# Pooled attention into soft MoE: one step for each hop of a batch's softmax over tokens, and another order of work within a step

**Profile.** How to read it: one execution, slowest core, us unless ns; L and a number is a source line. 1 busy time by engine, 2 the same in 40 slices (tenths; PEclk the granted TensorE clock), 3 DMA queues, 4 the chain that set the end, 5 groups by cost and what they waited for, 6 DMA issues and landing times.

```text
span 734.7 us, 11450 instructions
## 1 busy us (share of the span) xinstructions
PE 679.3 (92%) x4272; PEld 526.5 (72%) x4272; DVE 398.2 (54%) x667; ACT 330.1 (45%) x619; POOL 103.8 (14%) x106
## 2 busy tenths in 40 slices
PE   5777987998897798899999999999999999999997
PEld 2656766777674332588888888888888888888885
DVE  5685666655553437566545545455454454544543
ACT  2465665564553111665444434444344344433442
POOL 4384643633211100000000000000000000000000
PEclk9699999988998599999999999999999999999999
DMA  9789386346306499200100001001010010100101
GB/s 335 253 299 324 126 300 231 94 141 255 116 2 229 171 427 429 119 0 1 58 0 30 29 0 58 0 18 39 0 58 0 0 57 0 42 16 0 58 0 58
DMA packets 25227, 80.35 MB, mean 109 GB/s; under 512 B 6496, under 2 KB 14688, under 8 KB 22368
## 3 DMA queue, kind: packets, MB, share of 16 engines
q1 hardware_dynamic: 25184, 79.76, 29.2%
HBM read 70.32 MB, written 9.44 MB: 109 GB/s over the span
## 4 chain that ended last, share of the span: by engine, by line
PE 73%; DVE 3%; issue 1%; ACT 1%; ACTq 0%; DVEq 0%
PE bank L1388 18%; PE bank L1390 18%; PE bank L1389 18%; PE bank L1372 4%; PE bank L1322 2%; PE bank L1197 2%; PE bank L1218 2%; PE bank L1343 1%; PE bank L1170 1%; PE bank L1265 1%; PE bank L1280 1%; PE bank L1239 1%; DVE cT L1020 1%; PE bank L1312 1%; PE bank L1267 1%
## 5 line engine op out<-in xcount | busy, mean ns | idle before, releaser
L1388 PE MATMUL bank<-w_hi,r_hi 128*128 128x512 f32 x576 | 224.2, 389 | 1.4 <-DVE r_lo L1054 1.4
L1389 PE MATMUL bank<-w_lo,r_hi 128*128 128x512 f32 x576 | 224.1, 389 | 0.0
L1390 PE MATMUL bank<-w_hi,r_lo 128*128 128x512 f32 x576 | 224.1, 389 | 0.0
L1048 DVE SCALAR_TENSOR_TENSOR win_sb<-win_sb,sb_col 128x512 f32<-128x512 f32 x144 | 108.3, 752 | 197.8 <-ACT win_sb L806 197.7
L806 ACT ACTIVATE win_sb<-bank 128x512 f32<-128x512 f32 x144 | 86.1, 598 | 217.6 <-PE bank L1372 217.6
L1388 PEld LDWEIGHTS bank<-w_hi,r_hi 128*128 128x128 f32 x576 | 108.1, 188 | 24.4 <-DVE r_lo L1054 2.0
L1390 PEld LDWEIGHTS bank<-w_hi,r_lo 128*128 128x128 f32 x576 | 108.2, 188 | 22.4
L1389 PEld LDWEIGHTS bank<-w_lo,r_hi 128*128 128x128 f32 x576 | 108.1, 188 | 22.4
L1054 DVE SCALAR_TENSOR_TENSOR r_lo<-win_sb,sb_col,r_hi 128x512 fp32r<-128x512 f32 x144 | 107.4, 746 | 1.5 <-ACT r_hi L815 1.5
L815 ACT ACTIVATE r_hi<-win_sb,sb_col 128x512 fp32r<-128x512 f32 x144 | 103.2, 717 | 1.6 <-PE bank L1390 1.6
L900 DVE TENSOR_REDUCE mx<-bank 128x8 f32<-128x576 f32 x36 | 27.2, 756 | 72.7 <-PE bank L1197 65.4
(11 more groups left out here) (133 smaller groups left out, 594.2 us busy)
## 6 DMA issues: line engine op xcount, KB each, us to landing
early_third<-in_moe_w_dram SPq DMA_DIRECT2D x6, 2048.0 KB, 13.1
kvbuf<-in_k_dram SPq DMA_DIRECT2D x12, 768.0 KB, 4.4
kvbuf<-in_v_dram SPq DMA_DIRECT2D x12, 768.0 KB, 4.8
out_dram<-win_sb SPq DMA_DIRECT2D x36, 256.0 KB, 2.3
qbuf<-in_q_dram SPq DMA_DIRECT2D x8, 1024.0 KB, 7.9
early<-in_moe_w_dram SPq DMA_DIRECT2D x4, 2048.0 KB, 11.0
late<-in_moe_w_dram SPq DMA_DIRECT2D x4, 2048.0 KB, 16.4
win_sb<-in_moe_w_in_dram SPq DMA_DIRECT2D x4, 1024.0 KB, 6.5
```

Of the source, the lines that this page charges most:

```text
L1048: dve.scalar_tensor_tensor(out=g_sb[:, n % 2, :], in0=r_sb[:, n % 2, :], scalar=sb_col[:, 0:1], in1=r_sb[:, n % 2, :], op0=ALU.mult, op1=A ...
L1388: pe.matmul(acc, r2_hi[:, f % 2, toks], w_hi[:, f, :], start=(f == 0), stop=False)
L1389: pe.matmul(acc, r2_hi[:, f % 2, toks], w_lo[:, f, :], start=False, stop=False)
L1390: last = pe.matmul(acc, r2_lo[:, f % 2, toks], w_hi[:, f, :], start=False, stop=(f == F2C - 1))
```

**Timings so far.**

| what | value |
|---|---|
| median of 3 runs | 735.04 us (734.11 to 735.99) |
| the profiled execution | 736.46 us, its span 734.7 us |
| mean granted TensorE clock over the span | 0.954 |
| PE busy, whole span | 679.3 us (92%) |
| DVE / ACT / POOL busy | 54% / 45% / 14% |
| attention and softmax over tokens | 0 to 249 us |
| experts (w1, w2) and the turning of c | 249 to 306 us |
| final products | 306 us to the end |

**Computes.**

```python
# 8 batches, 8 heads, 576 tokens, head size 64, float32
k_p, v_p = mean of 8 neighbouring tokens of k, v            # 72 pooled keys
scores = (q @ k_p^T) / 8;  attn = softmax(scores over keys); x = attn @ v_p   # x: 4608 x 512
logits = x @ phi                                             # 4608 x 32 slots
d = softmax(logits over all 4608 tokens)                     # dispatch
slot_input = d.T @ x                                         # 32 x 512
slot_out[e] = relu(slot_input[e] @ w1[e]) @ w2[e]            # 8 experts, 4 slots each
c = softmax(logits over the 32 slots)                        # combine
y = c @ slot_out
out = (s * relu(y @ w_in) ** 2 + b) @ w_out
```

**Modification.**

- The softmax over tokens of a batch, counted in steps after its last logits, was: top and row in one step (1), exponential 2, B 2 and 3, BT 4, sums 5. It is now: top 1, row 2, exponential 3, B 3 and 4, BT 5, sums on PE 6, their addition on DVE 7. The pipeline has two steps more at its end, and the ring of `ex` 13 places in place of 12.
- The product for `sums` is written to the bank of B and BT, no longer to the bank MISC that logits, top and row share.
- PE's order within a step: logits fold, scores, top, row, queries, logits product, transposes of `ex`, keys and values, B, BT, sums. Before: queries, top, scores, keys and values, transposes of `ex`, logits product, logits fold, B, BT, sums, row.
- ACT takes a unit's exponential first; the copies out of PSUM of keys, values, weights, B and BT are made one step later than PE writes them. DVE copies the logits first.
- `qT` and `aT` have one buffer in place of two, `vphi` has two in place of one.
- `pm` is copied four times side by side on DVE and turned by one transpose; before, four products wrote it to four places. The running maximum is a tensor_scalar, and the difference of maxima is made within ACT's exponential.
- At the start `k_bd[1]` is cleared by POOL, and all first pieces of v are pooled there. `w_in` is loaded a little later.

```diff
-    EXR = 12
+    EXR = 13
-        qT = sb("qT", [P, 2, HP, P], where=att)
-        aT = sb("aT", [KEYS, 2, H, P], where=att)
+        qT = sb("qT", [P, HP, P], where=att)
+        aT = sb("aT", [KEYS, H, P], where=att)
-        vphi = sb("vphi", [KEYS, PH, SLOTS], where=att)
+        vphi = sb("vphi", [KEYS, 2, PH, SLOTS], where=att)
-        STEPS = group_step(B - 1) + 6
-
-        MAX_AT, EXP_AT, B_AT, BT_AT, SUMS_AT = 1, 2, (2, 3), 4, 5
+        TOP_AT, ROW_AT, EXP_AT, B_AT, BT_AT, SUMS_AT, KEEP_AT = 1, 2, 3, (3, 4), 5, 6, 7
+
+        STEPS = group_step(B - 1) + KEEP_AT + 1
...
         def weights_step(i):
-            return TPP * i + 3
+            return TPP * i + 2 if i else 3
         def natural_step(i, half):
-            return TPP * i + 2 + 2 * half if i else 4
+            return TPP * i + 3 + half if i else 4
...
-        MISC_USES = sorted([(U + 5, 1, "logits", sum(closes_logits(o) for o in range(U + 1))) for U in range(UNITS) if closes_logits(U)] +
-                           [(group_step(g) + MAX_AT, 0, "top", g) for g in range(B)] +
-                           [(group_step(g) + MAX_AT, 3, "row", g) for g in range(B)] +
-                           [(group_step(g) + SUMS_AT, 2, "sums", g) for g in range(B)])
+        MISC_USES = sorted([(U + 5, 0, "logits", sum(closes_logits(o) for o in range(U + 1))) for U in range(UNITS) if closes_logits(U)] +
+                           [(group_step(g) + TOP_AT, 1, "top", g) for g in range(B)] +
+                           [(group_step(g) + ROW_AT, 1, "row", g) for g in range(B)])
...
# gpsimd, at the start
+            pool.memset(k_bd[1][:, :, :], 0.0).then_inc(k_zero[1], 1)
             pool_piece(0, 0, 1, 0)
-            pool_piece(1, 0, 0, 1)
-            pool_piece(1, 0, 2, 2)
+            for u in range(PIECES):
+                pool_piece(1, 0, u, u + 1)
...
# scalar, within a step
+                U = n - 2
+                if 0 <= U < UNITS:
+                    act.wait_ge(sx_ready, U + 1)
+                    act.activation(ex[:, U % EXR], ex[:, U % EXR], ACT.Exp, scale=float(SCALE)).then_inc(e_ready, 1)
...
-                        act.wait_ge(fall_ready, g)
-                        act.activation(falls[:, g:g + 1], falls[:, g:g + 1], ACT.Exp).then_inc(fall_kept, 1)
+                        act.activation(falls[:, g:g + 1], tops[:, 1, g:g + 1], ACT.Exp, bias=tops[:, 1, g - 1:g],
+                                       scale=-1.0).then_inc(fall_kept, 1)
+                for i, u in pieces_with(value_step, n - 1):
+                    keep_values(i, u)
+                if n > 1:
+                    for i, u in pieces_with(key_step, n - 1):
                         keep_keys(i, u)
...
+                    for g in groups_at(n - 1, B_AT[half]):
...
+                for g in groups_at(n - 1, BT_AT):
...
+                if n < UNITS:
+                    keep_queries(n)
...
# vector, within a step
+                U = n - 5
+                if 0 <= U < UNITS and closes_logits(U):
...
+                    dve.tensor_copy(logits[:, unit_tile(U):unit_tile(U) + tiles, :],
+                                    bank[MISC][:, 0:tiles * SLOTS].rearrange("p (j s) -> p j s", s=SLOTS)).then_inc(misc_read, 1)
...
+                for g in groups_at(n, TOP_AT):
                     dve.wait_ge(pmT_ready, g + 1)
                     dve.reduce_max(tops[:, 0, g:g + 1], bank[MISC][:, 0:P], AX.X).then_inc(misc_read, 1)
...
-                        dve.tensor_tensor(tops[:, 1, g:g + 1], tops[:, 0, g:g + 1], tops[:, 1, g - 1:g], ALU.max).then_inc(top_ready, 1)
-                        dve.wait_ge(top_ready, g + 1)
-                        dve.tensor_tensor(falls[:, g:g + 1], tops[:, 1, g - 1:g], tops[:, 1, g:g + 1], ALU.subtract).then_inc(fall_ready, 1)
+                        dve.tensor_scalar(tops[:, 1, g:g + 1], tops[:, 0, g:g + 1], tops[:, 1, g - 1:g], None, ALU.max).then_inc(top_ready, 1)
...
+                    dve.tensor_copy(pm[:, 1:, :], pm[:, 0:1, :].to_broadcast([P, QUADS, SLOTS])).then_inc(pm_ready, 1)
...
# tensor, within a step
-                    for quad in range(QUADS):
-                        last = pe.matmul(bank[MISC][QUAD * quad:QUAD * (quad + 1), 0:P], pm[:, :], ident[:, :], start=True, stop=True)
-                    last.then_inc(pmT_ready, 1)
+                    pe.transpose(bank[MISC][:, 0:P], pm[:, 1:, :].rearrange("p a s -> p (a s)"), ident[:, :]).then_inc(pmT_ready, 1)
...
-                    misc_free("sums", g)
-                    pe.matmul(bank[MISC][:, P:P + 1], fold[:, :, :].rearrange("p a s -> p (a s)"), b_sb[:, 0, DEN:DEN + 1],
+                    pe.matmul(bank[B_B][:, P:P + 1], fold[:, :, :].rearrange("p a s -> p (a s)"), b_sb[:, 0, DEN:DEN + 1],
```

More of the change, by code:

```diff
@@ L218, in pooled_attention_soft_moe_squared_relu_kernel @@
         phi_zero = sem("phi_zero")
-        k_zero = sem("k_zero")
+        k_zero = [sem(f"k_zero{i}") for i in range(2)]
         dl_zero = sem("dl_zero")
@@ L429, in values_pooled @@
         def values_pooled(i, u):
[L431 to L439 removed]
+            return v_pooled, 2 * (PIECES * i + u + 1)
+        MISC_USES = sorted([(U + 5, 0, "logits", sum(closes_logits(o) for o in range(U + 1))) for U in range(UNITS) if closes_logits(U)] +
+                           [(group_step(g) + TOP_AT, 1, "top", g) for g in range(B)] +
+                           [(group_step(g) + ROW_AT, 1, "row", g) for g in range(B)])
         def misc_reads(kind, index):
@@ L592, in load_w_in @@
                 sp.dma_start(win_sb[:, c, :], w_in.rearrange("(p c) f -> p c f", p=P)[:, c, :]).then_inc(win_in, 16)
+            sp.wait_ge(l_ready, UNITS)
             load_w_in(0)
[L595 removed]
+            sp.wait_ge(b_ready, 2 * (B - 1))
             load_w_in(1)
@@ L654, in _ @@
                 for i, which, u in pool_pieces(n):
-                    pool_piece(which, i, u, 3 + POOLED.index((i, which, u)))
+                    pool_piece(which, i, u, 4 + POOLED.index((i, which, u)))
             pool.wait_ge(b_ready, 2 * B)
@@ L668, in keep_queries @@
                     act.wait_ge(s_ready, U - 1)
-                act.activation(qT[:, U % 2], bank[Q_B][:, :].rearrange("p (a g) -> p a g", a=HP), ACT.Copy).then_inc(qT_kept, 1)
+                act.activation(qT[:, :, :], bank[Q_B][:, :].rearrange("p (a g) -> p a g", a=HP), ACT.Copy).then_inc(qT_kept, 1)
             def keep_keys(i, u):
-                act.wait_ge(k_zero, 2)
+                act.wait_ge(k_zero[i % 2], 1)
                 act.wait_ge(kT_ready, PIECES * i + u + 1)
@@ L735, in _ @@
                     for half in range(2):
-                        if n == natural_step(i, half):
+                        if n - 1 == natural_step(i, half):
                             keep_natural(i, half)
[L738 to L745, removed]
+                for half in range(2):
+                    for g in groups_at(n - 1, B_AT[half]):
+                        act.wait_ge(b_ready, 2 * g + half + 1)
+                        if g:
+                            act.wait_ge(ps_ready, g)
+                        cols = slice(0, DEN + 1 - half)
+                        act.activation(b_sb[:, half, cols], bank[B_B][:, cols], ACT.Copy).then_inc(b_kept, 1)
@@ new lines, in _ @@
+                for g in groups_at(n - 1, BT_AT):
+                    act.wait_ge(bT_ready, g + 1)
+                    if g:
+                        act.wait_ge(ps_ready, g)
+                    act.activation(bT[:, :, :], bank[B_B][0:KEYS, 0:H * SLOTS].rearrange("k (h s) -> k h s", s=SLOTS),
+                                   ACT.Copy).then_inc(bT_kept, 1)
+                if n < UNITS:
+                    keep_queries(n)
+                if n == 0:
+                    keep_keys(0, 1)
+                    keep_keys(0, 2)
@@ L753, in _ @@
                     act.activation(l4[:, l4_cols(U)], bank[L_B][:, 0:P if is_mixed(U) else L4], ACT.Copy).then_inc(l4_kept, 1)
[L754 to L766, removed]
+                U = n - 3
+                if 0 <= U < UNITS:
+                    if U >= 2:
+                        act.wait_ge(l_ready, U - 1)
+                    for g in range(2):
+                        act.wait_ge(aT_ready, 2 * U + g + 1)
+                        act.activation(aT[:, HB * g:HB * (g + 1), :],
+                                       bank[A_B[g]][0:KEYS, :].rearrange("p (a g) -> p a g", a=HB), ACT.Copy).then_inc(aT_kept, 1)
             act.wait_ge(c_step, 2)
@@ L900, in _ @@
                     dve.reduce_max(m, scores, AX.X).then_inc(mx_ready, 1)
+                for g in groups_at(n, TOP_AT):
+                    dve.wait_ge(pmT_ready, g + 1)
+                    dve.reduce_max(tops[:, 0, g:g + 1], bank[MISC][:, 0:P], AX.X).then_inc(misc_read, 1)
+                for g in groups_at(n, ROW_AT):
+                    first, mixed = group_tiles(g), TPP * (g // 2) + MIXED
+                    rows = slice(HALF * (g % 2), HALF * (g % 2 + 1))
+                    row = bank[MISC][:, 0:SLOTS]
```

(142 more changed lines are left out.)

92 lines of the change are left out of this document (13 added, 79 removed).

**Estimate beforehand.** The prediction took PE to set the pace in the attention. From 735 us it subtracted 10 for waits, 5 for the clock and 1 for drain and start, giving 719 us, with a range of 708 to 730 us.

**After the run.** Change in run time: -2.7%.

The changed kernel takes 714.76 us (713.99 to 715.78, 4 runs) where the kernel before took 734.58 us (733.22 to 735.99, 4 runs): 19.8 us less, a ratio of 0.9731 with a 95% interval of 0.9708 to 0.9754. The profiled execution took 715.78 us, its span is 714.0 us.

What follows compares the result with a forecast made beforehand.

Steps and rivals of the forecast that it cites:

- 10 of the 12.6 us of waits go: In the attention, PE's four largest waits for the softmax over tokens make 12.6 us; 10 us expected to go.
- A third of the clock's 15 us comes back, 5 us: PE's lower granted clock between 40 and 228 us costs 15 us; fewer gaps should bring back a third, 5 us.
- Drain and start give 1 us: After the last unit and at DVE's start: less of the batch before and a shorter start save 1 us.
- The pace is set by PE, DVE and ACT have room: PE sets the pace in the attention; DVE, at 41 of 60 us, and ACT, at 35, should not become the bound.
- The feared opposite: Queries of the next step wait for ACT's late copies: 31 steps at 0.6 us, 19 us, about 738 us; slower 0.07.
- The 1.05 us maximum: DVE's running maximum, 1.05 us, would run under PE's scores, queries and transposes once top and row are in different steps.

**Why the prediction was right, and which of its terms were wrong.**

**The main cause.** Between the scores of unit 7 and of unit 35 the kernel got 24.8 us shorter (162.9 to 138.0 us). 13.9 us of it are idle time of PE, which in the old schedule waited inside one step for DVE to reduce, compare and read a bank that logits, top, row and sums shared. 10.9 us are shorter busy time of PE, of which 9 to 10 us are its higher clock (mean 0.92 to 1.00) and the rest work that went or moved behind the stretch. Start and drain gave 4.3 us back, and after them nothing changed.

Two parts of the change make this together: the hops, each in a step and with the bank of their own, and the new order within a step, with what came with it. The stretches of one execution of each kernel show what each does (us; "falls" counts how often the granted clock fell to 1.2 GHz in the stretch between the scores):

| kernel | time | scores of unit 7 to 35 | PE idle in it | clock, falls | drain |
|---|---|---|---|---|---|
| before | 739.1 | 162.9 | 18.7 | 0.92, 7 | 31.5 |
| before, useless products in PE's gaps | 729.5 | 154.3 | 9.8 | 0.98, 2 | 31.5 |
| before, cheap maximum alone | 731.4 | 150.6 | 14.3 | 0.97, 3 | 34.0 |
| hops split, nearly all of the old order | 725.3 | 151.7 | 16.0 | 0.98, 2 | 28.0 |
| the same and the cheap operations | 724.3 | 151.7 | 17.2 | 0.98, 2 | 28.1 |
| new order, hops put back | 730.1 | 156.0 | 11.4 | 0.92, 4 | 38.6 |
| changed, slow maximum | 715.5 | 139.0 | 5.7 | 1.00, 0 | 37.3 |
| changed | 714.8 | 138.0 | 4.8 | 1.00, 0 | 34.9 |

The times are medians; the changed kernel's stands beside 734.6 us for the kernel before, all others beside 739.1, and its stretches are compared with the same trace of the kernel before as theirs.

The hops are worth 14 to 15 us in either order (739.1 - 725.3, 730.1 - 715.5); by the ratios to the kernel before beside each, it is 11 us in the old order and 17 in the new, so the size is known to some 3 us only. They bring the clock back in both orders (0.92 to 0.98, 0.92 to 1.00). The new order is worth another 9 us, with the hops split (724.3 - 715.5) as without (739.1 - 730.1). It brings the idle time down (17.2 to 5.7 us, 18.7 to 11.4) and, with the hops put back, leaves the clock at 0.92. The cheap operations are worth hardly anything once the hops are split (725.3 - 724.3); in the old schedule the cheap maximum alone took 12.3 us off the stretch and brought 7 us in all (a ratio of 0.9904). The new order came with ACT's later copies, the second buffer of `vphi`, the column sums of `dl` in two products and the new start; these were not taken apart.

**What in the number was luck.** 719 us were forecast and 714.8 measured. The stretch between the scores gave 24.8 us where the terms for idle time and clock held 15, and start and drain took 4.3 us where 1 us of gain was counted. The two errors stand against each other: had start and drain gone as counted, the kernel would have come out near 709.5 us, at the edge of the stated range.

**"10 of the 12.6 us of waits go": right, and sized low.** In that stretch the waits of PE for the softmax over tokens were 15.7 us in all, and every one of them is gone. With 2.9 us of other waits gone too and 4.7 us of new ones, its idle time fell by 13.9 us. The mechanism was the one named: top and row in different steps, sums out of the shared bank, work at the head of PE's step whose inputs are a step old.

**"A third of the clock's 15 us comes back, 5 us": the term that was mis-sized.** It was 9 to 10 us between units 7 and 35, all that the clock had cost there, for it stays at 1.00 now. The idle time and the clock are not two separate losses: with dummy products put into PE's gaps, 10.5 us of extra work, the granted clock rose from 0.92 to 0.98, the other work became 10.1 us shorter, and the kernel took 0.989 of the time before. The sum of the idle time alone does not set the clock: the kernel with the split hops in the old order idles 17.2 us at 0.98, the one before 18.7 us at 0.92, and the new order with the hops put back 11.4 us at 0.92. In the kernel before, three of the seven falls come behind two gaps within one step (here 1.25 us ahead of sums and 0.87 us ahead of row), and what PE does next runs at the lower level of 1.2 GHz. The queries that take 0.64 us ahead of that step take 1.11 us behind it, as PE's timeline of the kernel before shows; idle time and its releaser are in brackets:

```profile
196.09 0.64 PE L1170 MATMUL bank<-ident,qbuf 128*128 128x128 f32 x4
...
201.04 0.35 PE L1289 MATMUL bank<-b_sb,fold 128*128 128x1 f32 x2 [1.25 <-DVE tops L924]
201.33 0.43 PE L1294 MATMUL bank<-vn,bT 72*32 72x64 f32 x16
202.62 0.55 PE L1301 MATMUL bank<-ident,tops 32*128 32x32 f32 x2 [0.87 <-DVE sums L958]
203.10 1.11 PE L1170 MATMUL bank<-ident,qbuf 128*128 128x128 f32 x4
204.01 2.13 PE L1197 MATMUL bank<-k_bd,qT 128*128 128x144 f32 x8
```

The Trainium skill says of this, on the page "TensorE: Matmul & The Clock Gate", section "What's actually happening", that "the default state is throttled, and activity releases the throttle". These traces agree: work without any use raised the clock from 0.92 to 0.98.

What exactly makes the clock fall is not shown. The other four falls come behind a single gap, of 0.77 to 1.72 us, while the longest gap of all, 2.03 us up to 125.04 us, was followed by none. The stretches of the kernel before behind the gap of 1.72 us, which ends at 116.90 us, and behind that of 2.03 us (columns as in the windows above):

```profile
117.00:118.00 1.00, 1.00 (x20) 0.81 (x21) 0.43 (x2) 0.00 (x0) 0.15 (x1) 0.67 0.84 141
118.00:119.00 1.00, 1.00 (x12) 0.58 (x10) 0.13 (x1) 0.18 (x1) 0.00 (x0) 0.50 0.86 344
125.00:126.00 1.00, 0.96 (x8) 0.92 (x9) 0.98 (x2) 0.00 (x0) 0.00 (x0) 1.00 1.00 426
126.00:127.00 1.00, 1.00 (x11) 1.00 (x10) 0.43 (x3) 0.93 (x5) 0.00 (x0) 1.00 1.08 459
```

**"Drain and start give 1 us": wrong in sign.** The drain after the last scores takes 34.9 us where it took 31.5. It is not the two more steps: the kernel with the same hops and the cheap operations in the old order drains in 28.1 us. It comes with the new order and what went with it: the three kernels that have it drain in 34.9, 37.3 and 38.6 us, the last with the hops put back. The drains of the old order with the hops split, of the changed kernel with the slow maximum, and of the new order with the hops put back (stretch, length, busy us of PE, PEld, DVE, ACT, POOL, granted clock, DMA share, GB/s):

```profile
207.44:235.52 28.08, 21.29 (x243) 15.03 (x242) 10.54 (x32) 9.66 (x24) 5.82 (x5) 0.83 0.58 225
191.07:228.35 37.28, 30.04 (x230) 19.36 (x229) 10.60 (x32) 9.06 (x24) 5.51 (x5) 0.59 0.47 170
207.70:246.26 38.56, 29.29 (x214) 18.17 (x213) 10.71 (x32) 9.19 (x23) 5.70 (x5) 0.58 0.45 164
```

The changed kernel's, from 193.86 to 228.74 us, has 27.52 us of PE at a clock of 0.67. Against the first of these lines PE idles for 7.4 us in place of 6.8, nearly the same, and is busy for 27.5 us in place of 21.3, with 12 instructions fewer. The 6 us are the lower clock: in the changed kernel it has fallen by 205 us, a third of the way into the drain, in the other only for its last 10 us. Which part of the new order lets it fall earlier was not tried. The start is 0.9 us longer in the profiled run of the changed kernel and 2.8 us shorter in that with the slow maximum, so nothing is read from it.

**"The pace is set by PE, DVE and ACT have room": right.** In the stretch of 138.0 us PE is busy for 133.3 us, DVE for 96.7, ACT for 94.0.

**The feared opposite.** The fear was that the queries would wait for ACT's copies out of the one query bank, now made a step late, in 31 steps at 0.6 us each, 19 us. It did happen in kind but not in size: eight waits, 2.7 + 1.1 + 0.9 = 4.7 us, about all that is left of PE's idle time. The price of each was right, 0.6 us on average; the number of steps that wait was not.

**The 1.05 us maximum.** The argument gave the operation its length and let it vanish under PE's work. That it vanishes is shown: with the slow form back in the changed kernel the time is 715.5 us against 714.8, and the stretch 139.0 us against 138.0. In the old schedule the cheap form alone brought the kernel to 0.9904 of the time before (0.985 to 0.9957). But the length was never the operation's own, as the last section shows.

**What to carry to other kernels.**

In a pipeline of in-order engines, give every hop of a short chain between two engines a step of its own, and put at the head of the waiting engine's step the work whose inputs are a step old. Let the hops not share a bank with work of another rhythm. Price a gap of TensorE at more than its length where the granted clock is under 1.00: here 13.9 us less idle time brought another 9 to 10 us of clock, and filling the gaps with useless products was a gain too. After such a change look at the drain: the same order of work that made the middle faster let the clock fall early there, and its drain took 35 and 37 us where the old order with the same hops took 28.

**What the runs showed of the hardware that was not expected.**

The maximum over 128x1 elements took 1.05 us in six of seven batches, and 0.16 us in the last, when POOL had no more to do. The timeline of the kernel before shows why: POOL's division of a unit starts 0.11 us ahead of it, and both end together, at 201.97 and 201.98 us.

```profile
200.82 1.15 POOL L645 TENSOR_TENSOR ex<-ex,den 128x576 f32<-128x576 f32 x1 [4.79 <-DVE den L921]
200.93 1.05 DVE L929 TENSOR_TENSOR tops<-tops 128x1 f32<-128x1 f32 x1
```

With the maximum alone as tensor_scalar, the same place shows it at 0.21 us under the same POOL operation, and the next operation with two tensor inputs is held in its stead, until 193.47 against POOL's 193.46 us:

```profile
192.31 1.15 POOL L645 TENSOR_TENSOR ex<-ex,den 128x576 f32<-128x576 f32 x1 [4.79 <-DVE den L921]
192.42 0.21 DVE L929 TENSOR_SCALAR tops<-tops 128x1 f32<-128x1 f32 x1
...
192.67 0.80 DVE L931 TENSOR_TENSOR falls<-tops 128x1 f32<-128x1 f32 x1
```

In the changed kernel with the slow form the maximum comes ahead of POOL's operation, and the same instruction takes 0.12 us, as in three other batches, and 0.16 us in the last. In the remaining two it began under another POOL operation, took 0.38 and 0.39 us, and ended within 0.02 us of that operation's end. The row of 176 us:

```profile
176.24 0.12 DVE L954 TENSOR_TENSOR tops<-tops 128x1 f32<-128x1 f32 x1
176.40 1.15 POOL L640 TENSOR_TENSOR ex<-ex,den 128x576 f32<-128x576 f32 x1 [3.74 <-DVE den L946]
```

The change's own copy of `pm` is held in the same way, 1.12 us at 155.04 us, ending 0.08 us behind POOL's operation, against 0.23 us in the last batch, at 210 us with POOL idle. Four of the eight copies took 0.94 to 0.96 us, one 0.76, and the first 0.23:

```profile
155.04 1.12 DVE L965 COPY pm<-pm 128x128 f32<-128x128 f32 x1
```

The Trainium skill, page "SBUF — State Buffer", section "SBUF: two separate sides", says that VectorE and GpSimd share a port pair as an exclusive lock, taken on VectorE's side by an operation with two SBUF inputs or in a 2-port mode, and that whichever starts first holds it for the whole instruction. These rows agree for the two-input operations and for the tensor_scalar that was not held, and for the copy if it ran in such a mode, which no row tells; no run here moved POOL's work alone, so the lock as the cause is the page's and fits these times, but is not shown by an experiment.
